# Attention and two MLPs on one core: queries and keys arrive by feature and are split by GpSimd; the values' product in three passes with a column of ones

### What does this kernel compute?

```python
def _attn_ref(q, k, v, s):          # q, k, v: (4, 8, 576, 64), s: (4, 8, 576)
    scores = scale * np.matmul(q, k.transpose(0, 1, 3, 2))
    causal = np.triu(np.ones((S, S), dtype=bool), k=1)
    cum = np.cumsum(np.maximum(s, 0.0), axis=-1)
    bias = -(cum[:, :, :, None] - cum[:, :, None, :])
    scores = np.where(causal, -1000000000.0, scores + np.minimum(bias, 0.0))
    scores = scores - np.max(scores, axis=-1, keepdims=True)
    attn = np.exp(scores)
    attn = attn / (np.sum(attn, axis=-1, keepdims=True) + 1e-09)
    return np.matmul(attn, v)
# then, on the heads side by side (x is 4 x 576 x 512):
#   x = x + relu(layernorm(x) * g_ln @ w_ch1) @ w_ch2
#   u = x + (x over positions @ U @ V);  u + relu(u @ w_ch1') @ w_ch2'
```

### Which lines change?

The host hands over queries and keys with the features first, (32, 64, 576). One DMA puts each of them twice, one below the other, on 128 partitions. GpSimd rounds the whole of it to float32r (1152 columns) and subtracts for the low part of the queries (64 partitions, 576 columns) and of the keys (128 partitions, 576 columns). The nine transposes a head and the evictions behind them are gone. The scale of 1/8 moves into VectorE's bias operation, with the cumulative sum scaled by 8 and the signs turned. The values' product now has three passes (high x high, high x low, low x high) onto the same 66 rows; row 64 is the sum of the probabilities, by a column of ones beside the values' high part. So no halves are added and no row sums are accumulated; ScalarE copies the 66 rows. The product's two parts are now 64 and 512 queries wide (before 256 and 320). The transposed probabilities use three PSUM banks in turn instead of two.

```diff
-PARTS = (0, 2 * P, S)
+PARTS = (0, D, S)
+DV = D + 2
...
+            def load_qk(u, p):
+                waits_apart(sp, (qk_lo_done, 2 * (u - 1)))
+                for a, src in enumerate((q, k)):
+                    sp.dma_start(qk_raws[p][:, a], src[bass.ds(u, 1)].to_broadcast([2, D, S])).then_inc(qk_loaded[p], 16)
...
+            def split_scores(u):
+                p = u % 2
+                waits_apart(pool, (qk_loaded[p], 32 * (u // 2) + 32), (scores_done, QT * (u - 1)))
+                pool.tensor_scalar(qk_his[p][:, :, 0:S], qk_raws[p][:], 1.0, 1.0, ALU.mult, ALU.mult).then_inc(qk_hi_done, 1)
+                pool.wait_ge(qk_hi_done, u + 1)
+                pool.tensor_tensor(qk_his[p][D:P, 0, 0:S], qk_raws[p][D:P, 0], qk_his[p][D:P, 0, 0:S].bitcast(F32), ALU.subtract).then_inc(qk_lo_done, 1)
+                pool.wait_ge(qk_lo_done, 2 * u + 1)
+                pool.tensor_tensor(k_los[p][:], qk_raws[p][:, 1], qk_his[p][:, 1, 0:S].bitcast(F32), ALU.subtract).then_inc(qk_lo_done, 1)
...
             pool.wait_ge(pads_done, 1)
+            for u in range(2):
+                split_scores(u)
             for u in range(HEADS):
...
                 split_values(u)
+                if u + 2 < HEADS:
+                    split_scores(u + 2)
                 if 4 <= u < 4 + JC:
                     split_second(u - 4)
...
-                    for pt in (pt_his[p], pt_los[p]):
-                        last = nc.tensor.matmul(ps_x[:, lo - begin:end - begin], v2[:, c].rearrange("p a d -> p (a d)"),
-                                                pt[:, c * ROW + lo:c * ROW + hi], start=(c == 0 and pt is pt_his[p]),
-                                                stop=(c == tiles - 1 and pt is pt_los[p]))
+                    bank = ps_x[0:DV, lo - begin:end - begin]
+                    high, low = (pt[:, c * ROW + lo:c * ROW + hi] for pt in (pt_his[p], pt_los[p]))
+                    nc.tensor.matmul(bank, v2[:, c, 0], high, start=(c == 0), stop=False)
+                    nc.tensor.matmul(bank, v2[:, c, 0], low, start=False, stop=False)
+                    last = nc.tensor.matmul(bank, v2[:, c, 1], high, start=False, stop=(c == tiles - 1))
...
# TensorE, head_alone
-                if not final:
-                    transpose_last(*after(m, p))
-                if more:
-                    transpose_q(*second(m, p))
-                if more:
-                    transpose_k(*second(m, p))
...
# ScalarE
-                nc.scalar.activation(at[:, 0:w], at[:, 0:w], ACT.Exp, bias=least, scale=-1.0,
-                                     accum_out=row_sum[:, p, i:i + 1]).then_inc(exp_done, 1)
+                nc.scalar.activation(at[:, 0:w], at[:, 0:w], ACT.Exp, bias=least, scale=-1.0).then_inc(exp_done, 1)
...
# VectorE, head_alone
-                if not first:
-                    out_sum(*before(m, p), 0)
-                if not final:
-                    last_low(*after(m, p))
-                if more:
-                    q_low(*second(m, p))
-                if more:
-                    k_low(*second(m, p))
...
# host
+        if name in ("q", "k"):
+            a = np.transpose(a, (0, 1, 3, 2)).reshape(HEADS, D, S)
```

More of the change, by code:

```diff
@@ L19 @@
 SP_PAD = QT * P
-PARTS = (0, 2 * P, S)
-MOST = max(PARTS[1], S - PARTS[1])
+PARTS = (0, D, S)
+DV = D + 2
 HALF = S // 2
@@ L24 @@
 SCALE = 1.0 / 8.0
+UNSCALE = 8.0
 MASK = 2.0 ** 30
@@ L121, in waits_apart @@
             eng.nop(nofuse=True)
-        ncum_dram = dram("ncum_dram", [HEADS, S])
+        cum_dram = dram("cum_dram", [HEADS, S])
         x_dram = dram("x_dram", [TOK, DM])
@@ L148, in chain_kernel @@
             ones = sbuf("ones", [HEADS, S], F32, start)
-            ncum = sbuf("ncum", [HEADS, S], F32, start)
+            cum = sbuf("cum", [HEADS, S], F32, start)
             mask = sbuf("mask", [P, P], F32, start)
@@ L157, in chain_kernel @@
             pt_his = [sbuf("pt_hi0", [P, pt_cols], F32R, small)]
-            ncum_b = [sbuf(f"ncum_b{p}", [P, S], F32, small) for p in range(2)]
+            cum_b = [sbuf(f"cum_b{p}", [P, S], F32, small) for p in range(2)]
             pt_his.append(sbuf("pt_hi1", [P, pt_cols], F32R, small))
@@ L161, in chain_kernel @@
             prob_2_0 = sbuf("prob_2_0", [P, FULL], F32, small)
-            q2s = [sbuf(f"q2{p}", [P, SP_PAD], F32R, small) for p in range(2)]
             prob_3 = sbuf("prob_3", [P, FULL], F32, small)
-            v2 = sbuf("v2", [P, QT, 2, D], F32R, small)
-            ot_low = sbuf("ot_low", [D, MOST], F32, small)
-            ot_sum = sbuf("ot_sum", [D, SP_PAD], F32, small)
+            v2 = sbuf("v2", [P, QT, 2, DV], F32R, small)
+            ot = sbuf("ot", [DV, SP_PAD], F32, small)
             x_head = sbuf("x_head", [P, QT, D], F32, small)
             neg_max = sbuf("neg_max", [P, QT], F32, small)
-            row_sum = sbuf("row_sum", [P, 2, QT], F32, small)
-            inv_sum = sbuf("inv_sum", [P, 2, QT], F32, small)
-            pad = sbuf("pad", [P, 224], F32, small)
+            inv_sum = sbuf("inv_sum", [P, QT, 1], F32, small)
+            k_los = [sbuf(f"k_lo{p}", [P, S], F32R, small) for p in range(2)]
+            pad = sbuf("pad", [P, 352], F32, small)
             pt_los = [sbuf("pt_lo0", [P, pt_cols], F32R, small), pt_lo1]
-            k_his = [sbuf(f"k_hi{p}", [P, S], F32R, small) for p in range(2)]
-            k_los = [sbuf(f"k_lo{p}", [P, S], F32R, small) for p in range(2)]
+            qk_his = [sbuf(f"qk_hi{p}", [P, 2, SP_PAD], F32R, small) for p in range(2)]
             prob = [sbuf(f"prob{p}", [P, SP_PAD], F32, small) for p in range(2)]
-            q_raw = sbuf("q_raw", [P, QT - 1, D], F32, small)
-            k_raw = sbuf("k_raw", [P, QT - 1, 2, D], F32, small)
-            last_raw = sbuf("last_raw", [P, 2, D], F32, small)
+            qk_raws = [sbuf(f"qk_raw{p}", [P, 2, S], F32, small) for p in range(2)]
             v_raw = sbuf("v_raw", [P, QT, D], F32, small)
@@ L225, in chain_kernel @@
         ident_set, ident_done, mask_done = sem("ident_set"), sem("ident_done"), sem("mask_done")
-        const_b_done, pads_done = sem("const_b_done"), sem("pads_done")
-        s_loaded, s_pos_done, ncum_done, ncum_stored = sem("s_loaded"), sem("s_pos_done"), sem("ncum_done"), sem("ncum_stored")
-        q_loaded, k_loaded, last_loaded, v_loaded = sem("q_loaded"), sem("k_loaded"), sem("last_loaded"), sem("v_loaded")
+        const_b_done, pads_done, ones_done = sem("const_b_done"), sem("pads_done"), sem("ones_done")
+        s_loaded, s_pos_done, cum_done, cum_stored = sem("s_loaded"), sem("s_pos_done"), sem("cum_done"), sem("cum_stored")
+        qk_loaded, v_loaded = [sem(f"qk_loaded{p}") for p in range(2)], sem("v_loaded")
         c_loaded = [sem(f"c_loaded{p}") for p in range(2)]
         x_stored = sem("x_stored")
[L231 to L234, removed]
+        qk_hi_done, qk_lo_done = sem("qk_hi_done"), sem("qk_lo_done")
         v_hi_done, v_split = sem("v_hi_done"), sem("v_split")
@@ L271, in chain_kernel @@
         spread_done, u_done, u_stored = sem("spread_done"), sem("u_done"), sem("u_stored")
-        q_f, k_f, v_f = (a.rearrange("b h s d -> (b h s) d") for a in (q, k, v))
+        v_f = v.rearrange("b h s d -> (b h s) d")
         def width(i):
@@ L302, in prob_of, with pt_bank, tiles_since @@
             return own[i], neg_max[:, i:i + 1]
[L304 to L310, removed]
+        def pt_bank(p, i):
+            return (up[0], up[1], ps_pt[:])[(QT * p + i) % 3]
+        def tiles_since(p, i):
+            n = QT * p + i
+            return 3 if n >= 3 else n + 2 * QT - next(x for x in range(2 * QT - 1, -1, -1) if x % 3 == n % 3)
         def before(m, p):
@@ L316, in after @@
             return (m + 1, 0) if p else (m, 1)
-        def second(m, p):
-            return (m + 1, p)
         LAST_M = HEADS // 2 - 1
@@ L447, in store_mixed @@
                 sp.dma_start(tiles_of(u_dram, TILE0[n] + 2 * half, 2), x_in[:]).then_inc(u_stored, 16)
[L449 to L457, removed]
+            load_qk(0, 0)
+            load_qk(1, 1)
+            sp.wait_ge(cum_done, 1)
+            sp.dma_start(cum_dram, cum[:]).then_inc(cum_stored, 16)
+            sp.wait_ge(cum_stored, 16)
             for p in range(2):
@@ L604, in _ @@
             pe.wait_ge(pads_done, 1)
[L606 to L636, removed]
+            pe.wait_ge(ones_done, 1)
             def scores(m, p, i):
                 u = 2 * m + p
-                q2, k_hi, k_lo = (a[p] for a in (q2s, k_his, k_los))
+                q2, k_hi, k_lo = qk_his[p][:, 0], qk_his[p][:, 1], k_los[p]
                 if i == 0:
-                    pe.wait_ge(q_lo_done, u + 1)
-                    pe.wait_ge(k_lo_done, u + 1)
-                    pe.wait_ge(l_lo_done, u + 1)
+                    pe.wait_ge(qk_lo_done, 2 * u + 2)
                 wait(pe, biased_done, QT * u + (i - 2 if i < 2 else i - 1 if i < QT - 1 else 0))
@@ L658, in transpose_probs @@
                 u = 2 * m + p
```

(56 more changed lines are left out.)

106 lines of the change are left out of this document (25 added, 81 removed).

### What did one profiled run look like?

How to read it: one execution, slowest core, us unless ns; L and a number is a source line. 1 busy time by engine, 2 the same in 40 slices (tenths; PEclk the granted TensorE clock), 3 DMA queues, 4 the chain that set the end, 5 groups by cost and what they waited for, 6 DMA issues and landing times.

```text
span 1115.6 us, 21040 instructions
## 1 busy us (share of the span) xinstructions
PE 1053.2 (94%) x6936; PEld 933.7 (84%) x6936; DVE 810.8 (73%) x1732; ACT 556.7 (50%) x1265; POOL 339.2 (30%) x377
## 2 busy tenths in 40 slices
PE   6788888888898999999999999999999999999998
PEld 5677777777786898889888888888988888989887
DVE  6899999999458768867867867976865866765532
ACT  5788888887434344444444434543423432433321
POOL 1154443212106424333424232333332323332100
PEclk9999999999799999999999999999999999999999
DMA  5745545445251321322231342432142233223141
GB/s 156 231 120 133 124 121 131 124 120 156 64 154 57 114 76 57 106 85 77 76 113 58 101 164 98 153 116 89 57 134 99 71 97 112 84 86 113 58 125 46
DMA packets 156260, 118.71 MB, mean 106 GB/s; under 512 B 86496, under 2 KB 131552, under 8 KB 156192
## 3 DMA queue, kind: packets, MB, share of 16 engines
q1 hardware_dynamic: 156192, 117.80, 35.4%
HBM read 98.82 MB, written 18.95 MB: 106 GB/s over the span
## 4 chain that ended last, share of the span: by engine, by line
PE 89%; ACT 3%; DVE 3%; issue 2%; DMA 1%; SPq 1%; POOL 0%; ACTq 0%; DVEq 0%; POOLq 0%
PE ps_up L752 9%; PE ps_up L754 9%; PE ps_up L753 9%; PE ps_acc L799 6%; PE ps_acc L798 6%; PE ps_acc L800 6%; PE ps_s L799 5%; PE ps_s L798 5%; PE ps_s L800 5%; PE ps_x L682 5%; PE ps_s L652 3%; PE ps_pt L663 3%; ACT prob L929 2%; PE ps_up L663 2%; PE ps_up L628 2%
## 5 line engine op out<-in xcount | busy, mean ns | idle before, releaser
L752 PE MATMUL ps_up<-z,w 128*128 128x256 f32 x896 | 255.5, 285 | 4.7 <-DVE z L1272 3.7
L754 PE MATMUL ps_up<-z,w 128*128 128x256 f32 x896 | 254.4, 284 | 0.0
L753 PE MATMUL ps_up<-z,w 128*128 128x256 f32 x896 | 254.3, 284 | 0.0
L564 POOL TENSOR_TENSOR w_f<-raw 128x256 f32<-128x256 f32 x64 | 69.1, 1080 | 411.2 <-DMA raw<-in_moe_w_ch 404.2
L752 PEld LDWEIGHTS ps_up<-z,w 128*128 128x128 f32 x896 | 171.8, 192 | 10.6 <-DVE z L1272 4.1
L753 PEld LDWEIGHTS ps_up<-z,w 128*128 128x128 f32 x896 | 172.1, 192 | 5.1
L754 PEld LDWEIGHTS ps_up<-z,w 128*128 128x128 f32 x896 | 172.5, 192 | 0.0
L798 PE MATMUL ps_acc<-w_hi,h 128*128 128x512 f32 x320 | 127.1, 397 | 1.9 <-DVE x_res L1298 1.9
L799 PE MATMUL ps_acc<-w_lo,h 128*128 128x512 f32 x320 | 127.1, 397 | 0.0
L800 PE MATMUL ps_acc<-w_hi,h 128*128 128x512 f32 x320 | 126.2, 395 | 0.0
L1094 ACT ACTIVATE h<-cs 128x768 fp32r<-128x768 f32 x64 | 54.1, 846 | 125.7 <-DVE cs L1385 125.7
(11 more groups left out here) (170 smaller groups left out, 2646.7 us busy)
## 6 DMA issues: line engine op xcount, KB each, us to landing
raw<-in_moe_w_ch SPq DMA_DIRECT2D x80, 512.0 KB, 3.6
ncum_b<-ncum_dram SPq DMA_DIRECT2D x32, 288.0 KB, 3.5
x_in<-x_dram SPq DMA_DIRECT2D x18, 512.0 KB, 4.2
k_raw<-in_k SPq DMA_DIRECT2D x64, 128.0 KB, 2.5
u_dram<-x_in SPq DMA_DIRECT2D x9, 512.0 KB, 2.8
q_raw<-in_q SPq DMA_DIRECT2D x32, 128.0 KB, 3.1
v_raw<-in_v SPq DMA_DIRECT2D x32, 128.0 KB, 2.2
w_f<-in_moe_w_ch SPq DMA_DIRECT2D x4, 1024.0 KB, 8.3
```

The source lines that it names most:

```text
L564: pool.tensor_tensor(to[:, I5, 1], a21, a22, ALU.add).then_inc(s1_done, 1)
L752: nc.tensor.matmul(bank, w_hi, z_hi, start=(start and c == 0), stop=False, skip_group_check=True)
L753: nc.tensor.matmul(bank, w_hi, z_lo, start=False, stop=False, skip_group_check=True)
L754: last = nc.tensor.matmul(bank, w_lo, z_hi, start=False, stop=(stop and c == 1), skip_group_check=True)
```

### How fast was the old version?

| what | value |
|---|---|
| measured, median of 3 runs | 1117.84 us |
| span of the profiled execution | 1115.6 us |
| TensorE / VectorE / ScalarE / GpSimd busy, whole span | 94% / 73% / 50% / 30% |
| DMA share of 16 engines in 100 to 150 us | 0.51 |
| low part of keys / of queries, VectorE, 512 columns | 685 / 683 ns |
| sum of the two halves, VectorE, 320 and 256 columns | 477 and 416 ns |
| high part of keys / of queries, ScalarE, 512 columns | 597 / 580 ns |
| lower half to SBUF, ScalarE, 320 and 256 columns | 434 and 380 ns |
| reading the accumulated row sum, ScalarE, five a head | 193 ns each |
| values' high and low part, GpSimd, 320 columns | 720 and 861 ns |

### What happened to the run time?

The edit cost 17.0% of the run time.

The changed kernel takes 1307.09 us (1306.72 to 1311.13, 4 runs) against 1117.59 us before: a ratio of 1.170, with a 95% interval of 1.168 to 1.172. It is 190 us slower, where 16 us less was forecast.

The account below looks back on a forecast made before the run. TensorE was to bound plain heads at about 6.9 us, GpSimd heads 4 to 19 at 8.7; 22 us saved and 6 lost, with no gain at the start, gave about 16 less: 1101 us, 1084 to 1118 in 8 of 10 cases.

Parts of the forecast that it names:

- The sum: Attention heads: 16 plain heads save 22 us, 16 with weights lose 6, the start gains nothing; about 16 us less, 1101 us.
- the ways to the other side: GpSimd's copy and subtractions cost more, 9.6 us in heads 4 to 19, 7.3 in others, later start: 1124 us; slower 0.17.
- The start gains nothing, since the first scores wait for about 4.5 us of GpSimd work: Start of the attention: no saving, as the first scores now wait for about 4.5 us of GpSimd work.
- GpSimd sets the pace in heads 4 to 19: Heads 4 to 19: GpSimd needs 8.7 us a head and sets the pace; 16 heads lose 0.4 us each.
- a head with a slice: Heads 4 to 19, where GpSimd also splits a second-layer weight slice, 2.3 us; forecast at 8.7 us of GpSimd.
- The other half: Plain heads: GpSimd at 6.4 us stays under TensorE's about 6.9; 16 heads save 1.4 us each, 22 us.
- Removing 1.17 us of transposes, adding 0.6 of values' product: TensorE, each head: 1.17 us of transposes removed, 0.6 added for 4,800 streamed columns instead of 3,200; net -0.6 us.
- Most of the exponential's wait goes: TensorE's 0.86 us wait for ScalarE's exponential: another 0.8 us a head off, as ScalarE and VectorE each lose some 2.6.

### Why was the prediction wrong?

The prediction was 1101 us, 16 less than before; the changed kernel took 1307.09, 190 more.

**The main cause is a load, and it had no term.** The sum counted engine work only: transposes off TensorE, evictions off ScalarE and VectorE, splits onto GpSimd. The load of queries and keys was rewritten too, from rows by position to a broadcast `to_broadcast([2, D, S])`, and was not costed at all. With each of the two copies loaded by a DMA of its own, 64 rows slowest, the kernel took 1139.56 us: the shape of that one access pattern is worth 168 of the 190 us. What matters is the size of the slowest dimension, not the broadcast and not the number of loads: the same four loads a head with a slowest dimension of 4 gave 1213.07 us, and with 2 and no broadcast 1317.92 us. The bias rows (the broadcast cumulative sums) queued behind them landed in 3.6 us with 64, 6.9 with 4 and 12.5 with 2. The Trainium skill, "DMA: Bandwidth & Descriptors", "Why a DMA increments its semaphore by 16 and not by 1", says that the number of engines is the largest up to 16 that divides the slowest dimension of both access patterns; its section "Rules for kernel authors" names "a leading zero-stride broadcast of c copies" as the trap. The traces agree: with 2 there are floors of 46 to 55 GB/s at a share of 0.13 of the sixteen engines, with 4 floors of 97 GB/s at 0.25. A rewritten load should have been a term of the sum, at least as one of the ways to the other side.

**Why it cost so much.** Two things suffer from it: the loads themselves, for which GpSimd waited 129.5 us, and every transfer queued behind them. The 288 KB of cumulative sums, unchanged, went from 3.5 to 13.3 us, and VectorE waited 155.5 us for them. With one line of the kernel before changed so that this broadcast alone had 2 slowest, that kernel took 1228.78 us instead of 1118.72, because its queries then landed in 8.2 us instead of 3.1.

**"The start gains nothing, since the first scores wait for about 4.5 us of GpSimd work."** In the changed kernel the first head's output came 31 us later (60.4 for 29.3 us), and the loads were why: GpSimd's first split began at 15.7 us. With the loads mended it began at 6.2 us and the output came at 30.1, so apart from the loads this step held.

**"GpSimd sets the pace in heads 4 to 19."** Its costs were fairly sized: 1.15 us for the copy (forecast 1.2 to 2.28), 1.41 for each subtraction (1.45), together 4.0 us where 4.9 were put in. So a head with a slice costs GpSimd 7.8 us of busy time (43.2 of 50 us at 9.0 us a head) and not 8.7. The step from a busy engine to the pace was wrong. With the loads mended and the bias rows first, spreading the weight slices over 27 heads changed 1129.15 us to 1132.18, which is no gain. The other half, faster heads where GpSimd has no slice, didn't come either.

**"Removing 1.17 us of transposes, adding 0.6 of values' product."** Both were near: nine transposes put back (of the probabilities, in the kernel with mended loads) cost 31 us, 0.98 us a head, and the long part of the product took 2.2 us at the full clock (187.16 to 189.32 us of the trace) for 1.3 before, its short part 0.2 us for 0.5, together 0.6 more.

**"Most of the exponential's wait goes."** The forecast took 0.8 us a head off for it, because ScalarE and VectorE would each lose 2.6 us of work (they lost 1.8 and 2.2). The step failed, and it's the second error, hidden under the first. The long part of the values' product became an unbroken block of fifteen matmuls (ten before), 2.2 us on TensorE at the full clock and 2.6 in a head that began it at the lower one, and ScalarE's program has the copy of that product ahead of the last exponential. So ScalarE stood idle behind TensorE (2.3 us in one head), and TensorE then behind ScalarE (1.1 us). Emptier engines didn't shorten a wait that the program order makes. Moving that exponential ahead of the copy took 1132.18 to 1110.79 us. Even then the wait didn't go, it moved: TensorE had waited 1.1 us a head for the exponential before the change, and in this version waits 1.1 us a head for VectorE's last low part. In the same way the bias rows' load, placed behind six others, closed a ring over two heads; moving it to the front gave 10.4 us.

**TensorE's clock had no term either.** Before, the clock in the attention was granted at 1.00 (2.4 GHz). With mended loads it was 0.87: there were stretches of some 3 us at 0.50 (1.2 GHz), and they began after TensorE had stood waiting (in one place idle from 159 to 160 us and for a third of 161 to 162, then at 0.50 from 163 to 165), though not every wait was followed by one (idle from 177 to 178 us, with the clock at 1.00 before and after). A group of four score matmuls of the last tile took 0.96 us in one head and 0.53 two heads later. Part of what was taken off TensorE was given back so: with the loads mended and the bias rows first, 11 of 24 heads in the middle of the stage took 9.8 us and 13 took 8.2. When the exponential was moved the clock was 1.00 again and all took 8.0; that makes some 17 of the 21 us that this move gave. When a third of the values' product was then left out, the clock was 0.92: 16 of the 24 heads took 7.5 us, 8 took 8.8, and the time fell by 5.6 us only. The Trainium skill, "TensorE: Matmul & The Clock Gate", "Part 1: The HAM clock gate", gives the same two levels and ties them to how busy the array has been; the traces agree with that.

With all three mended (loads, their order, the exponential) and the weight slices spread, the kernel takes 1110.79 us. That lies inside the predicted range of 1084 to 1118, but it doesn't bear the prediction out: the range was for the change as written, with the loads alone mended it took 1139.56 us, and the moves that followed were no part of it. A head in the middle takes 8.0 us where it took 8.36 before, so 0.4 us less in heads with and without a slice, and not 1.4 less in the one kind and 0.4 more in the other. The mended version is 0.5% faster than the kernel before; whether that kernel would gain from the same moves was not run. What sets the 8.0 us is only partly settled. The chain of waits from 150 to 250 us has no GpSimd in it: it goes from the long values' product to ScalarE's copy of it, the last high part, VectorE, and back to TensorE, once a head. But the three changes of the product's cut and place gained nothing.

### What carries over to other kernels?

Cost every DMA that a diff rewrites, and read its access pattern from the outside in: in these runs a slowest dimension of 2 in the source decided, though the destination had 128 partitions. The sign in the profile was a DMA row of one tenth with a steady 50 GB/s, and other, untouched loads that land several times later; the wait is then reported for the victim. And before counting a wait as gone because its engine has less to do, look at what stands ahead of the operation in that engine's program. A mean over a stage can also hide two kinds of heads: list the time from each to the next, and the clock beside it.

### What did the runs show of the hardware that was not expected?

- Loads with a slowest dimension of 2 showed floors of 46 to 55 GB/s at a DMA share of 0.13 (two of sixteen engines), with 4 of 97 GB/s at 0.25. An unchanged load of 288 KB queued behind those with 2 landed after 13.3 us instead of 3.5.
- Cutting one DMA into two of 64 partitions each, with twice the issues (0.55 us each on the sync queue), made the kernel 168 us faster, because the slowest dimension went from 2 to 64 with it: the same four loads with 2 slowest left it at 1317.92 us.
- GpSimd's one-operand copy of 1152 columns took 1151 ns where its multiply by a column of ones took 2282 ns.
- Removing work from TensorE can cost clock: 1.00 became 0.92 when a third of the values' product was left out and nothing else was changed. Two heads in three then took 0.4 us less and the third 0.8 more, so that the mean in the middle of the stage stayed at 8.0 us.
